# A recurrent attention stage whose outputs are written token-major instead of channel-major

**Profiler page.** One profiled execution on the slowest core, in us unless ns is written; L12 is line 12 of the kernel. 1 busy time (PEld: TensorE's weight loads), 2 busy tenths in 40 slices (PEclk: granted clock), 3 DMA queues, 4 the chain that ended last, 5 costly groups with the idle time before them and its releaser, 6 DMA issues.

```text
span 386.2 us, 13007 instructions
## 1 busy us (share of the span) xinstructions
PE 370.3 (96%) x5264; PEld 332.7 (86%) x5264; DVE 237.8 (62%) x425; ACT 203.9 (53%) x378; POOL 62.3 (16%) x83
## 2 busy tenths in 40 slices
PE   6889899999999999899999999999999999999996
PEld 5778788888887234699999999999999999999996
DVE  7455667677775803787575557665656575566662
ACT  5444666665542324766555556555655555565552
POOL 7632565665400200000000000000000000000000
PEclk9599999999999999999999999999999999999999
DMA  8406999999946999100020002000200020002002
GB/s 257 155 4 211 410 409 407 410 407 409 342 172 240 371 423 381 57 2 0 0 84 0 3 0 81 0 0 0 81 0 0 0 81 0 0 2 81 0 2 81
DMA packets 18677, 53.73 MB, mean 139 GB/s; under 512 B 2944, under 2 KB 11136, under 8 KB 18272
## 3 DMA queue, kind: packets, MB, share of 16 engines
q1 hardware_dynamic: 18256, 53.45, 36.3%
q10 hardware_dynamic: 400, 0.00, 0.1%
HBM read 48.73 MB, written 4.72 MB: 138 GB/s over the span
## 4 chain that ended last, share of the span: by engine, by line
PE 86%; DVE 2%; issue 1%; ACT 1%; DVEq 0%; ACTq 0%
PE out_ps L1208 52%; PE h_ps L1191 6%; PE score_ps L946 5%; PE inc_ps L956 3%; PE wide L1129 3%; PE wide L1153 3%; PE y_ps L978 2%; PE turn_ps L938 2%; PE y_ps L973 2%; PE x_ps L964 2%; PE inc_ps L1003 1%; PE inc_ps L1010 1%; PE wide L1174 1%; DVE acc L788 1%; PE wide L1115 1%
## 5 line engine op out<-in xcount | busy, mean ns | idle before, releaser
L1208 PE MATMUL out_ps<-w_hi,act_hi 128*128 128x384 f32 x384 | 128.7, 335 | 1.1 <-DVE act_lo L918 1.1
L1208 PE MATMUL out_ps<-w_lo,act_hi 128*128 128x384 f32 x384 | 129.1, 336 | 0.0
L1208 PE MATMUL out_ps<-w_hi,act_lo 128*128 128x384 f32 x384 | 128.3, 334 | 0.0
L913 DVE TENSOR_TENSOR act<-relu_h 128x512 f32<-128x512 f32 x96 | 66.4, 691 | 73.3 <-ACT relu_h L668 73.3
L668 ACT ACTIVATE relu_h<-h_ps 128x512 f32<-128x512 f32 x96 | 57.5, 599 | 90.1 <-PE h_ps L1191 90.1
L1208 PEld LDWEIGHTS out_ps<-w_lo,act_hi 128*128 128x128 f32 x384 | 72.0, 188 | 3.9
L1208 PEld LDWEIGHTS out_ps<-w_hi,act_hi 128*128 128x128 f32 x384 | 72.1, 188 | 1.4 <-ACT act_hi L671 1.4
L1208 PEld LDWEIGHTS out_ps<-w_hi,act_lo 128*128 128x128 f32 x384 | 72.1, 188 | 0.0
L918 DVE TENSOR_TENSOR act_lo<-act,act_hi 128x512 fp32r<-128x512 f32 x96 | 66.4, 692 | 5.0 <-ACT act_hi L671 1.0
L671 ACT ACTIVATE act_hi<-relu_h 128x512 fp32r<-128x512 f32 x96 | 60.8, 633 | 3.8
L1191 PE MATMUL h_ps<-mix_t,gin 128*128 (+1 forms) x96 | 37.4, 391 | 0.3 <-DVE gin L896 0.3
(11 more groups left out here) (162 smaller groups left out, 420.9 us busy)
## 6 DMA issues: line engine op xcount, KB each, us to landing
w_sb<-in_w SPq DMA_DIRECT2D x16, 768.0 KB, 9.4
rk<-in_rk_t SPq DMA_DIRECT2D x22, 512.0 KB, 6.8
w_room<-in_w SPq DMA_DIRECT2D x8, 768.0 KB, 7.8
vals<-in_rkv_n SPq DMA_DIRECT2D x24, 192.0 KB, 5.8
out_dram<-y_sb SPq DMA_DIRECT2D x5, 768.0 KB, 3.5
w_early<-in_w SPq DMA_DIRECT2D x4, 768.0 KB, 6.5
w_w<-in_w SPq DMA_DIRECT2D x4, 768.0 KB, 7.3
w_in_sb<-in_w_in SPq DMA_DIRECT2D x3, 1024.0 KB, 13.4
```

The source lines that it names most:

```text
L913: nc.vector.tensor_tensor(act[f % 2][:, :], relu_h[f % 2][:, :], relu_h[f % 2][:, :], ALU.mult).then_inc(act_done, 1)
L1208: last = nc.tensor.matmul(out_ps[t][:, 0:DM], a[f % 4][:, tok], w[:, f], start=(f == 0 and i == 0), stop=(f == NF - 1 and i == 2))
```

**Timings so far.**

| | before |
|---|---|
| time, median of 3 runs (lowest, highest) | 387.74 us (386.08, 389.27) |
| time of the profiled execution, its span | 387.92 us, 386.2 us |
| TensorE busy in the span | 370.3 us (96%) |
| VectorE, ScalarE, GpSimd busy | 237.8 us, 203.9 us, 62.3 us |
| TensorE's granted clock, mean | 0.986 of full speed |
| DMA from 12 to 28 us, from 43 to 58 us | 42 GB/s, 409 GB/s |
| TensorE's share of the chain that ended last | 86% |

**Computes.**

```python
# r, k, v: (4, 8, 768, 48)   w, u: (8, 48)          batch B, heads H, tokens S, channels D
state = zeros(B, H, D, D)
for t in range(S):
    cur = einsum('bhd,bhe->bhde', u[None] * k[:, :, t], v[:, :, t])
    y[:, :, t] = einsum('bhd,bhde->bhe', r[:, :, t], state + cur)
    state = w[None, :, :, None] * state + einsum('bhd,bhe->bhde', k[:, :, t], v[:, :, t])

x = y.transpose(0, 2, 1, 3).reshape(3072, 384)
logits = x @ phi                                     # phi (384, 32)
d = softmax(logits, axis=0)                          # over the tokens
slot_input = (d.T @ x).reshape(8, 4, 384)
slot_out[e] = relu(slot_input[e] @ w1[e]) @ w2[e]    # w1 (8, 384, 1024), w2 (8, 1024, 384)
x = softmax(logits, axis=1) @ slot_out
out = relu(x @ w_in) ** 2 @ w_out                    # w_in (384, 2048), w_out (2048, 384)
```

**Patch.** The operands of the output matmuls change places: the scores and the queries are now the stationary operand, the values and the state the moving one, and the outputs come token-major. For odd batches the two halves of a chunk's tokens land on swapped partitions, and the swap is carried through to the last stores, of which there are now three a group. The transposition now makes the channel-major copy for the logits, and the token-major copy is the output itself; the first two pairs are kept in a tile `staged` until the gather of the chunk before has read `x_sb`. The logits move from the first unit of a chunk to the second, the gather from the second to the fourth, in one piece per batch. The copies are given out anew between ScalarE and VectorE. Two pieces of w1 are loaded in the first chunk, and later pieces move up by two.

```diff
@@ stage constants and tiles @@
-SWAP = MASKS + 4
-FOLD = SWAP + QUADS
+FOLD = MASKS + QUADS
-    swap = place("swap", [P, PAIR])
+    staged = place("staged", [P, B, STAGED])
@@ sync: loads @@
+            sp.wait_ge(inc_mm, 2)
+            load_w1(0, 0)
+            sp.wait_ge(score_mm, HP)
+            load_w1(0, 1)
             sp.wait_ge(inc_mm, HP)
             for hp in range(2):
                 load_vals(1, hp)
                 load_rows(1, hp + 2)
             for half in range(2):
-                load_w1(0, half)
+                load_w1(1, half)
             for hp in range(2, HP):
                 load_vals(1, hp)
                 load_rows(*later(1, hp, 2))
-                load_w1(1, hp - 2)
-            with sp.Fori(2, CH - 1) as c:
+                load_w1(2, hp - 2)
+            with sp.Fori(2, CH - 2) as c:
                 for hp in range(HP):
                     load_vals(c, hp)
                     load_rows(*later(c, hp, 2))
-                    load_w1(2 * c - 2 + hp // 2, hp % 2)
+                    load_w1(2 * c - 1 + hp // 2, hp % 2)
...
@@ sync: stores @@
-                sp.dma_start(out[g], y_sb[:, :, :]).then_inc(y_out, 16)
+                store(out[g], slice(0, P), slice(0, P), slice(0, B, 2))
+                for j in range(2):
+                    store(out[g], SUBS[1 - j], SUBS[j], slice(1, B, 2))
@@ scalar @@
-            def copy_ya(n, hp):
+            def copy_y(n, hp, odd):
+
+                into = staged[:, :, 2 * D * hp:2 * D * (hp + 1)] if hp < 2 else x_sb[:, :, 2 * D * hp:2 * D * (hp + 1)]
+                into = into.rearrange("p (a o) e -> p o a e", o=2)
+                part = y_ps[:, :].rearrange("p (o w) -> p o w", o=2)[:, :, 0:SPARE].rearrange("p o (a e) -> p o a e", e=2 * D)
                 sc.wait_ge(y_mm, n + 1)
...
+                nc.scalar.activation(into[:, 0:1 + odd], part[:, 0:1 + odd], ACT.Copy).then_inc(y_done, 1)
...
+            def turned_x(n, hp):
                 sc.wait_ge(x_mm, n + 2)
...
+                nc.scalar.activation(x_t[0:2 * D, hp], x_ps[0:2 * D, :].rearrange("p (b t) -> p b t", t=P), ACT.Copy
+                                     ).then_inc(xt_done, 1)
+
+            def move_staged(c):
+
+                sc.wait_ge(gather_mm, c + 2)
+                nc.scalar.activation(x_sb[:, :, 0:STAGED], staged[:, :, :], ACT.Copy).then_inc(moved, 1)
@@ vector: a chunk @@
             def chunk(c, first):
                 for hp in range(HP):
                     n = HP * c + hp
-                    if not first or hp > 0:
-                        copy_yb(n - 1, (hp - 1) % HP)
+                    last = isinstance(c, int) and c == CH - 1
                     advance(c, hp)
-                    if not (isinstance(c, int) and c == CH - 1 and hp == HP - 1):
+                    if hp == HP - 1 and not first:
+                        gathered(c - 1, turn_ps[:, 0:XC])
+                    if not (last and hp == HP - 1):
                         mask_scores(*later(c, hp, 1))
-                    if hp == 0 and not first:
+                    if hp == 1 and not first:
                         ve.wait_ge(lg_done, HP * c + LEAD)
                         new_peaks(c - 1, lg_sb[:, :])
-                    if hp == 1 and not first:
-                        gathered(c - 1, (spare_a[:, 0:XHALF], spare_b[:, 0:XC - XHALF]))
+                    if (last or hp < HP - 1) and (not first or hp > 0):
+                        turned_x(n - 1, (hp - 1) % HP)
@@ tensor @@
             def turn_x(hp):
                 for b in range(B):
-                    last = nc.tensor.transpose(x_ps[:, P * b:P * b + PAIR], x_t[0:PAIR, hp, b],
-                                               swap[0:PAIR, :] if b % 2 else ident[0:PAIR, 0:PAIR])
+                    last = nc.tensor.transpose(x_ps[0:2 * D, P * b:P * (b + 1)], x_of(hp, b), ident[:, :])
                 last.then_inc(x_mm, 1)
...
+            def within(hp, j, b, h):
+                nc.tensor.matmul(into_y(j, h, b), scores[hp % 2][SUBS[j], h, b], vals[hp][SUBS[j], b, D * h:D * (h + 1)],
+                                 start=(b < 2 and h == 0), stop=False, skip_group_check=True)
 
             def from_state(hp, j, b, h):
                 state = state_b[KEY_ROWS[h], b] if j else state_a[KEY_ROWS[h], hp, b]
-                return nc.tensor.matmul(into_y(j, h ^ (b % 2), b), state, queries[KEY_ROWS[h], hp // 2, hp % 2, b, j],
+                return nc.tensor.matmul(into_y(j, h, b), queries[KEY_ROWS[h], hp // 2, hp % 2, b, j], state,
                                         start=False, stop=False, skip_group_check=True)
...
+            def gather(sums):
+                for b in range(B):
+                    last = nc.tensor.matmul(sums[SLOTS * b:SLOTS * (b + 1)], disp[:, SLOTS * b:SLOTS * (b + 1)],
+                                            x_sb[:, b], start=True, stop=True)
+                last.then_inc(gather_mm, 1)
...
@@ tensor: a chunk @@
                     unit_state(hp)
+                    if hp == 3:
+                        pe.wait_ge(kt_done, w + hp)
+                        gather(turn_ps[:, 0:XC])
 
                     pe.wait_ge(const_step, IDENT)
                     pe.wait_ge(q2_done, w + hp)
...
@@ tensor: after the last unit @@
+            pe.wait_ge(xt_done, UNITS - 1 + LEAD + 1)
             slot_logits(range(HP - 1))
-            pe.wait_ge(ya_done, UNITS + LEAD)
-            pe.wait_ge(yb_done, UNITS)
-            slot_logits(range(HP - 1, HP)).then_inc(lg_mm, 1)
-            turn_x(HP - 1)
+            pe.wait_ge(y_done, UNITS + LEAD)
+            for b in range(0, B, 2):
+                nc.tensor.transpose(x_ps[0:2 * D, P * (b // 2):P * (b // 2 + 1)], x_of(HP - 1, b), ident[:, :])
+            pe.wait_ge(y_odd_done, 1)
+            for b in range(1, B, 2):
+                last = nc.tensor.transpose(turn_ps[0:2 * D, P * (b // 2):P * (b // 2 + 1)], x_of(HP - 1, b), ident[:, :])
+            last.then_inc(x_mm, 1)
...
```

More of the change, by code:

```diff
@@ L130, in program @@
     disp = place("disp", [P, P])
-    phi_sb = [place(f"phi_sb{i}", [P, HP, SLOTS]) for i in range(2)]
+    phi_sb = place("phi_sb", [P, HP, SLOTS])
     w_sb = place("w_sb", [P, HP])
@@ L349, in _ @@
             load_rows(0, 3)
[L350 to L354, removed]
+            sp.dma_start(phi_sb[0:2 * D], phi.rearrange("(a r) s -> r a s", r=2 * D)).then_inc(phi_in, 16)
             load_rows(1, 0)
@@ L372, in _ @@
                     load_rows(*later(c, hp, 2))
-                    load_w1(2 * c - 2 + hp // 2, hp % 2)
+                    load_w1(2 * c - 1 + hp // 2, hp % 2)
+            for hp in range(HP):
+                load_vals(CH - 2, hp)
+                load_rows(*later(CH - 2, hp, 2))
+                if hp < 2:
+                    load_w1(E - 1, hp)
+                else:
+                    load_w2(0, hp - 2)
             for hp in range(HP):
                 load_vals(CH - 1, hp)
-                if hp + 2 < HP:
+                if hp < 2:
                     load_rows(CH - 1, hp + 2)
-                load_w2(hp // 2, hp % 2)
+                    load_w2(1, hp)
             for e in range(W2_EARLY, W2_LATE):
@@ L407, in _ @@
                     sp.wait_ge(out_back, B // 2 * (CH - 1) + t - B // 2 + 1)
-                sp.dma_start(out[CH - 1][:, t], y_sb[:, t]).then_inc(y_out, 16)
-            sp.wait_ge(y_out, 16 * (CH - 1 + B))
+                if t % 2 == 0:
+                    store(out[CH - 1], slice(0, P), slice(0, P), slice(t, t + 1))
+                else:
+                    for j in range(2):
+                        store(out[CH - 1], SUBS[1 - j], SUBS[j], slice(t, t + 1))
+            sp.wait_ge(y_out, STORES * 16 * (CH - 1) + 16 * B // 2 * STORES)
         @block.gpsimd
@@ L781, in new_peaks, with gathered @@
                 nc.vector.tensor_scalar(NEW_PEAK, PEAK, -1.0, OLD_PEAK, ALU.mult, ALU.min).then_inc(peak_done, 1)
-            def gathered(c, parts):
+            def gathered(c, sums):
                 ve.wait_ge(alpha_done, c + 1)
[L786 to L789, removed]
+                ve.wait_ge(gather_mm, c + 2)
+                nc.vector.scalar_tensor_tensor(acc[:, :], acc[:, :], ALPHA, sums, ALU.mult, ALU.add).then_inc(acc_done, HP)
             def chunk(c, first):
@@ L966, in turn_x, with into_y @@
                 last.then_inc(x_mm, 1)
[L968 to L974, removed]
+            def into_y(j, h, b):
+                at = BANK * (b % 2) + 2 * D * (b // 2) + D * h
+                return y_ps[SUBS[j ^ (b % 2)], at:at + D]
@@ L979, in from_state, with output_within @@
                                         start=False, stop=False, skip_group_check=True)
-            def output_front(hp):
[L984 to L988, removed]
-                    from_state(hp, 0, b, 0)
-                    last = from_state(hp, 1, b, 1)
+            def output_within(hp):
+                for pair in range(0, B, 2):
+                    for h in range(2):
+                        for b in range(pair, pair + 2):
```

(34 more changed lines are left out.)

157 lines of the change are left out of this document (72 added, 85 removed).

**Outcome.** Slower: a run takes 1.4% more time than it did.

The changed kernel took 393.08 us as the median of 4 runs (392.20 to 395.09), beside 388.18 us of the kernel before (386.08 to 389.27): a ratio of 1.014, with a 95% interval from 1.008 to 1.020. The change made the kernel slower by 1.4%.

A forecast was written before the change was run, and what follows sets the result against it. TensorE was taken to set the time, busy 15.97 of a steady chunk's 16.62 us. From 387.7 us, minus 4.9 over five chunks, plus 1.0 given back, came 383.8 us, range 380.8 to 388.0.

The forecast's parts named there:

- The end costs 0.9 us.: After the last output: copying, turning and copying it again before the last logits was estimated to give back 0.9 us.
- Each output instruction gets cheaper, since it moves 48 columns and not 64; 0.5 us a chunk.: Output matmuls on TensorE: 32 instructions fall from 0.46 to 0.40 us, saving 0.12 us a unit, 0.5 a chunk.
- The wait for VectorE's sums goes.: After the gather TensorE waits about 0.6 us for VectorE's sums; scores placed there remove that wait.
- The gather gets 0.2 us cheaper, and the saving comes in five chunks.: Gather of 8 instructions, not 16: perhaps 0.2 off 0.84 us; all savings together 1.0 us a chunk, 4.9 over five.
- The first chunks keep their waits, 0.: First chunk: it keeps its waits for the second chunk's rows, whose trigger doesn't move; no change in time.
- The early pieces of w1 give nothing.: Two early w1 loads: they use idle DMA time and end the last loads sooner, but nothing on the chain waited: 0.
- The split stores cost some 0.1 us.: Output stores: splitting them was put at some 0.1 us of added time.
- The strongest way to slower: a late copy of the outputs in every unit.: ScalarE's added work delays y's copy; TensorE waits 0.4 us before every unit's output; about 392 us; slower by over 1%: 0.06.

**Why the prediction was wrong.**

It forecast 383.8 us, a gain of 4 us; the kernel took 393.1, and the one before 388.2. The main cause of the outcome is the end of the attention stage. The token-major outputs must there be copied, turned and copied again before the last logits. From the start of the last chunk to the first product with w1 the profiled execution took 28.0 us instead of 23.1, 4.9 us more, of the 7.2 us by which its span is longer. The clock is part of it: TensorE was busy for only 2.35 of the 4 us after the last output, its granted clock then fell from 1.00 to 0.50, and the gather and all up to the experts ran at half speed. Filler matmuls in these waits, which only add work, kept the clock at 1.00 and cut the stretch from the last unit to w1 from 16.6 to 13.8 us. The clock fell there in all eight profiled token-major kernels without that filler and in none of the three with it. With it alone the kernel took 391.4 us; that the median fell by less than the stretch, 1.7 us, is within the noise of the two.

- **"The end costs 0.9 us."** The extra steps were seen, but their price was an estimate without a working, and it had no term for the clock. This step failed twice. The serial steps cost 1.9 us even in the fully repaired kernel (25.0 us against 23.1, the filler in it), and the idle time in them cost the clock: 2.8 us more. Clearing PSUM for the experts (0.91 us on VectorE), which had stood in a wait before, now stood in front of a copy that all waited for; moving it away alone shortened the stretch by 1.4 us (15.2 us), but the clock still fell and the kernel took 394.4 us.
- **"Each output instruction gets cheaper, since it moves 48 columns and not 64; 0.5 us a chunk."** This failed. 32 instructions took 0.45 us after and 0.46 before. In bursts of their own, the old form (48 wide stationary operand, 64 moving columns) took 13.4 ns an instruction and the new form (64 wide, 48 columns) 14.7. With 64 for both it was about 13.6, and with 48 for both 11.3. Swapping operands shortens one and widens the other, and the prediction priced only the moving one. Its 12.5 ns had been read off the state increments next to it, taken for matmuls of the new form; half of them have a stationary operand 48 wide (16 loads of 32), and that half made the mean so low.
- **"The wait for VectorE's sums goes."** This held. The scores follow the gather at once, and TensorE's waits in a steady chunk fell from 0.65 to 0.26 us. It is nearly all of the gain: busy time fell by 0.05 us only, and a chunk takes 16.18 us instead of 16.62, 0.44 saved and not 1.0. Its size was off: of the 0.6 us counted between the gather and 61.45, TensorE stood idle for 0.33 and worked on outputs in the rest.
- **"The gather gets 0.2 us cheaper, and the saving comes in five chunks."** The 8 wider instructions took 0.79 us where 16 took 0.84, 0.05 saved. And of the 4.9 us counted for five chunks, the three steady ones saved 1.28 in all; the second chunk saved nothing.
- **"The first chunks keep their waits, 0."** This failed. From the third unit to the third chunk the kernel took 29.8 us instead of 26.9. The rows of the third chunk queue among four pieces of w1 in the second; one landed 10.7 us after its issue. They came as late before (GpSimd began on them at 47.98 us, after the change at 47.90), but there TensorE waited only 0.5 us for copies of ScalarE in those units; now more of ScalarE's copies, that of the outputs among them, stand behind the queries made from those rows, and it waited 2.0 us, which is 1.5 of the 2.8 lost. Putting the copy of the outputs ahead of them didn't cure it (393.8 us, 29.5 us). Two pieces of w1 fewer in that chunk did: 26.8 us for the stretch, 391.3 us for the kernel.
- **"The early pieces of w1 give nothing."** This held: in the kernel before, the new order of loads alone made 386.8 us against 387.0, and the changed kernel with the old order took 393.9. The change moved the pieces up but left the second chunk four of them, so it freed nothing where it mattered.
- **"The split stores cost some 0.1 us."** This was off by 1.4. The last odd tile goes out in two stores of half the partitions, and from the last copy to the end it takes 4.9 us instead of 3.4, in the changed kernel and in the kernel before with only its stores split (388.7 us beside 387.7). With whole stores it is 3.4 again, and the changed kernel took 392.5 us.
- **"The strongest way to slower: a late copy of the outputs in every unit."** The copy was late, but in the second chunk, when rows were late, and not in every unit; in steady chunks it is in time.

With the four losses (clock, clearing, rows, stores) repaired the token-major kernel takes 387.2 us, as the kernel before beside it does: 1.2 us gained in three steady chunks, 1.9 lost at the end. It stays 3.4 us above the forecast: of the 4.9 us of gain that the forecast counted, 1.2 were there.

**What to carry to other kernels.**

Price the last pass through a pipeline on its own: what hides between units in the steady state becomes a chain there, and if TensorE waits in it, its clock can fall and everything behind it slow down, as here for 10 us; a few matmuls that nobody reads, put into those waits, can be worth more than they cost. Before an operand swap is credited with the columns it saves, charge it the stationary operand that it widens, and measure the two forms back to back; and see that a group whose price is borrowed holds one form only. When an operation is moved onto an engine's queue, look at what stands in front of it there and when its inputs come in the worst chunk, not in the steady one.

**What the runs showed that had not been expected.**

- The clock fell after several short waits in a row, none of them over 0.8 us. The kernel before was busy for 3.72 of 4 us from 118 to 122 and kept 1.00; the changed one, at 2.35, fell to 0.50 and did not rise until 131 us, though TensorE was busy for all of 126 to 130. But not every such stretch costs the clock: in the second chunk the changed kernel was busy for 2.73 of the 4 us from 46 to 50, for 0.85 of the first 2, and kept 1.00.
- The spread of the kernel before goes mostly with the clock at its start: in one set of 15 executions the mean clocks were 0.987 to 1.000 and the times 384.3 to 388.1 us, and filler in the first 14 us brought the mean clock to 0.998 and the median down by 1.4 us.
- A last store of 192 KB in two halves of 64 partitions makes the end 1.5 us longer than in one piece, with the same bytes.
